# Decay exponents of a gated-memory stage summed by TensorE instead of broadcast through DRAM

### What does this kernel compute?

```python
for t in range(S):
    m_new  = maximum(f_gate[t] + m, i_gate[t])
    f_stab = exp(f_gate[t] + m - m_new)
    i_stab = exp(i_gate[t] - m_new)
    C = f_stab * C + i_stab * outer(v[t], k[t])
    n = f_stab * n + i_stab * k[t]
    y[t] = sigmoid(o_gate[t]) * (C @ q[t]) / maximum(abs(n @ q[t]), 1)
x = moe(y)          # experts' causal attention, top 2 of 4
out = mixer(x)      # token mixing, then channel mixing
```

### Which lines change?

The running sums are made on 48 rows: three copies of the 16, which are then cut into a first bf16 part, the bf16 part of what is left, and the rest. A constant matrix `selx` of zeros and ones, times these rows, puts any head's sum on all 128 partitions or columns in PSUM: TensorE adds the key's and the query's exponent there (`expo`), and ScalarE takes one exponential of the whole tile. A second small product (`egrow`) gives the decay towards the state, in the slot `B6` that `back` also uses; `gb`, `cs`, `gend` and the buffer in DRAM go. In the first two tiles TensorE adds the causal mask too; in the others GpSimd's mask is kept. Scores now use slot `S0` alone and `expo` slot `S1`. The gates are made in four parts, the last two inside VectorE's loop; four of the six sigmoids move into ScalarE's loop; the first weights are loaded later, in the loop; the doubled columns of `xn` are copied by ScalarE (`x_twice`).

```diff
-        order = [("cols", 0)]
+        order = [("expo", 0)]
         for t in range(NT + 3):
             if t < NT:
                 order.append(("scores", t))
-            if t == 0:
-                order.append(("cols", 1))
             if 1 <= t <= NT:
                 order.append(("cell", t - 1))
                 if t - 1 < NS:
                     order.append(("state", t - 1))
+            if t + 1 < NT:
+                order.append(("expo", t + 1))
             if 2 <= t <= NT + 1:
                 order.append(("back", t - 2))
+            if B <= t + 1 < NT:
+                order.append(("egrow", t + 1))
             if t >= 3:
                 order.append(("xT", t - 3))
...
+        SIG_AT = 2
+        GATE_PARTS = [(0, P), (P, 2 * P), (2 * P, 4 * P), (4 * P, S)]
+        GATES_LATE = {1: 2, 4: 3}
+        first_at = {3 + 2 * j: j for j in range(N_FIRST)}
...
-            for j in range(RW):
-                piece_load(pool, j)
...
             def decay(t):
 
-                b, c = seq[t] // CHUNKS, seq[t] % CHUNKS
-                g = gb[t % RG]
...
+                ps = wait_filled(act, ("expo", t))
...
-                for h in range(H):
-                    last = nc.scalar.activation(dec[t % 2][:, h, :], g[:, h, :], ACT.Exp,
-                                                bias=cs[:, c, b * H + h:b * H + h + 1])
-                last.then_inc(dec_ok, 1)
+                nc.scalar.activation(dec[t % 2][:, :, :], ps[:, :].rearrange("p (h t) -> p h t", h=H), ACT.Exp)\
+                    .then_inc(free(("expo", t)), 1)
...
+            decay(0)
             for t in range(NT + 3):
-                if t == 0:
-                    state_decay(0)
-                if t < NT:
-                    decay(t)
+                if t >= 3:
+                    x_twice(t - 3)
                 if 1 <= t <= NT:
                     y_evac(t - 1)
                 if t + 1 < NT:
-                    state_decay(t + 1)
+                    decay(t + 1)
+                if B <= t + 1 < NT:
+                    query_decay(t + 1)
+                if t == SIG_AT:
+                    sigmoids(OG_ORDER[OG_EARLY:])
                 if t >= 3:
                     xT_hi(t - 3)
...
             dve.wait_ge(gates_in, 32)
-            gate_chain(0, 0, P)
-
-            cols_evac(0, 0, 1)
-            gate_chain(1, P, S)
-            cols_evac(1, 1, CHUNKS)
+            gate_chain(*GATE_PARTS[0])
+            gate_chain(*GATE_PARTS[1])
...
+            def expo(t):
+
+                b, c = seq[t] // CHUNKS, seq[t] % CHUNKS
+                cols = slice(c * P, (c + 1) * P)
+                ps = claim(("expo", t))
+                pe.wait_ge(selx_ok, b + 1)
+                pe.wait_ge(parts_ok, 1 + next(k_ for k_, (lo, hi) in enumerate(GATE_PARTS) if hi > c * P))
+                for j in range(2):
+                    bank = slice(512 * j, 512 * (j + 1))
+                    heads = selx[:, b * H * P:(b + 1) * H * P].rearrange("p (a h t) -> p a h t", a=PAIRS, h=2)
+                    nc.tensor.matmul(ps[:, bank], gc_parts[:, 1, cols], heads[:, :, j, :],
+                                     start=True, stop=False, skip_group_check=True)
+                    if t < B:
+                        nc.tensor.matmul(ps[:, bank], causal_b[:, :], ident_b[:, :].unsqueeze(1).to_broadcast([P, PAIRS, P]),
+                                         start=False, stop=False, skip_group_check=True)
+                    for a in range(PAIRS):
+                        h = PAIRS * j + a
+                        at = (b * H + 2 * a + j) * P
+                        last = nc.tensor.matmul(ps[:, h * P:(h + 1) * P], selx[:, at:at + P], gc_parts[:, 0, cols],
+                                                start=False, stop=True, skip_group_check=True)
+                last.then_inc(full(("expo", t)), 1)
+
+            def egrow(t):
+
+                b, c = seq[t] // CHUNKS, seq[t] % CHUNKS
+                ps = claim(("egrow", t))
+                for a in range(PAIRS):
+                    at = (b * H + 2 * a) * P + HALF
+                    last = nc.tensor.matmul(ps[:, a * P:(a + 1) * P], selx[:, at:at + P],
+                                            gc_parts[:, 0, c * P:(c + 1) * P], start=True, stop=True)
+                last.then_inc(full(("egrow", t)), 1)
```

More of the change, by code:

```diff
@@ L75, in mlstm_moe_mixer @@
         zero_b = sb("zero_b", [P, BLK + 1], BF16)
-        warm = sb("warm", [P, 1])
+        warm = sb("warm", [P, 4])
+        sel = sb("sel", [3 * BH, BH], BF16)
+        block1 = sb("block1", [3 * BH, 1])
+        block2 = sb("block2", [3 * BH, 1])
         causal_b = sb("causal_b", [P, P], BF16)
@@ L105, in __call__ @@
             def __call__(self, name, shape, dt=F32):
-                size = 4
+                size = 2 if dt == BF16 else 4
                 for d in shape[1:]:
@@ L124, in mlstm_moe_mixer @@
         main, x_reg, w_reg, tok_reg, raw_reg, wo_reg = regions
-        RA, RG = 4, 2
+        RA = 4
+        GR = 3 * BH
         main.at(0)
@@ L136, in mlstm_moe_mixer @@
                 EARLY = main.pos
-        gb = [tok_reg(f"gb{r}", [P, H, P]) for r in range(RG)]
+        selx = tok_reg("selx", [GR, BH * P], BF16)
+        gc = tok_reg("gc", [GR, 2, S])
+        gc_left = tok_reg("gc_left", [GR, 2, S])
+        gc_cut = tok_reg("gc_cut", [GR, 2, S], BF16)
+        gc_parts = tok_reg("gc_parts", [GR, 2, S], BF16)
         sig = main("sig", [P, NT, D])
@@ L143, in mlstm_moe_mixer @@
         eg = [main(f"eg{r}", [P, PAIRS, P]) for r in range(2)]
-        RE = 4
-        gend = [main(f"gend{r}", [P, PAIRS]) for r in range(RE)]
         RC = 2 * B
@@ L151, in mlstm_moe_mixer @@
         xm = main("xm", [P, D])
[L152 to L157, removed]
+        xn = [main(f"xn{r}", [P, KC * P]) for r in range(2)]
+        prep = [x_reg(nm, [GR, S]) for nm in ("fgs", "brel", "m_run", "alog", "keep_flat")]
+        fgs, brel, m_run, alog, keep_flat = prep
         keep = keep_flat[:, :].rearrange("p (c t) -> p c t", c=CHUNKS)
@@ L362, in mlstm_moe_mixer @@
             kind = key[0]
-            if kind in ("scores", "att") or key in TAIL_LIST:
+            if kind == "att" or key in TAIL_LIST:
                 take(key, ("S0", "S1"))
-            elif kind == "cols":
+            elif kind == "scores":
+                take(key, ("S0",))
+            elif kind == "expo":
+                take(key, ("S1",))
+            elif kind == "egrow":
                 take(key, ("B6",))
@@ L413, in mlstm_moe_mixer @@
         gates_in = sem("gates_in")
-        OG_AHEAD = 3
         OP = 6
+        OG_ORDER = [0, 3, 1, 4, 2, 5]
+        OG_EARLY = 2
         og_in = [sem(f"og_in{r}") for r in range(OP)]
-        g_out = sem("g_out")
+        sel_ok = sem("sel_ok")
+        selx_ok = sem("selx_ok")
         consts = sem("consts")
@@ L421, in mlstm_moe_mixer @@
         vprep = sem("vprep")
-        gcum_ok = sem("gcum_ok")
-        brel_ok = sem("brel_ok")
+        parts_ok = sem("parts_ok")
         sig_ok = sem("sig_ok")
-        dec_ok = sem("dec_ok")
         masked = sem("masked")
-        eg_ok = sem("eg_ok")
-        gend_ok = sem("gend_ok")
         qg_ok = sem("qg_ok")
@@ L433, in mlstm_moe_mixer @@
         xn_ok = sem("xn_ok")
+        xd_ok = sem("xd_ok")
         gstep = sem("gstep")
@@ L453, in mlstm_moe_mixer @@
         tile_in = [sem(f"tile_in{r}") for r in range(RA)]
-        gb_in = [sem(f"gb_in{r}") for r in range(RG)]
         piece_in = [sem(f"piece_in{r}") for r in range(RW)]
@@ L520, in _ @@
         def _(sp):
-            sp.dma_start(fgs[:, :], fg).then_inc(gates_in, 16)
-            sp.dma_start(brel[:, :], ig).then_inc(gates_in, 16)
+            sp.dma_start(fgs[:, :], fg.unsqueeze(0).to_broadcast([3, BH, S])).then_inc(gates_in, 16)
+            sp.dma_start(brel[:, :], ig.unsqueeze(0).to_broadcast([3, BH, S])).then_inc(gates_in, 16)
             def load_qk(t):
@@ L545, in load_kv @@
                 sp.dma_start(vone[r][:, 0:H * HD1], v1[n]).then_inc(tile_in[r], 16)
[L547 to L550, removed]
-                b, c = seq[t] // CHUNKS, seq[t] % CHUNKS
[L552 to L573, removed]
+            for t in range(NT):
+                load_qk(t)
+                load_kv(t)
             for f in range(PHASES):
@@ L608, in piece_lo @@
                 pool.wait_ge(w_lo_ok, j + 1)
-            for j in range(RW):
-                piece_load(pool, j)
+            nc.gpsimd.memset(sel[:, :], 0.0).then_inc(sel_ok, 1)
+            for k_ in range(3):
+                pool.wait_ge(sel_ok, k_ + 1)
+                nc.gpsimd.affine_select(out=sel[:, :], in_=sel[:, :], compare_op=ALU.not_equal, fill=1.0,
+                                        base=-BH * k_, pattern=[[-1, BH]], channel_multiplier=1).then_inc(sel_ok, 1)
             nc.gpsimd.memset(ident[:, :], 0.0).then_inc(vprep, 1)
@@ L623, in _ @@
             nc.gpsimd.tensor_copy(ident_r[:, :], ident[:, :]).then_inc(consts, 1)
-            for j in range(RW):
```

(131 more changed lines are left out.)

21 lines of the change are left out of this document (2 added, 19 removed).

### Where does the old version spend its time?

The page is one execution under the profiler, slowest core; times in us unless marked ns, Lnnn a source line. Parts: engine busy times, 40 slices in busy tenths (PEclk is TensorE's granted clock), DMA queues, the critical chain, the costliest instruction groups (busy, mean ns, idle before and its releaser), DMA issues. The chain is left out here.

```text
span 402.4 us, 7206 instructions
## 1 busy us (share of the span) xinstructions
PE 348.6 (87%) x2712; PEld 310.3 (77%) x2712; DVE 203.6 (51%) x446; ACT 184.5 (46%) x463; POOL 70.7 (18%) x66
## 2 busy tenths in 40 slices
PE   0496866679859899999997798899999999999996
PEld 0385755668848789898886687888998999998996
DVE  7738457455535978768787744462221322232222
ACT  3768758664434776756776542442111111111110
POOL 5236453541000111100053433000000000000000
PEclk9997769686986999999999899999999999999999
DMA  7989666410060412403024220000000100010001
GB/s 241 302 255 233 190 202 177 132 52 3 0 158 0 119 41 44 116 2 78 2 81 113 65 72 27 2 0 2 0 2 0 67 0 0 2 56 11 0 2 65
DMA packets 24482, 29.31 MB, mean 73 GB/s; under 512 B 1664, under 2 KB 20880, under 8 KB 24448
## 3 DMA queue, kind: packets, MB, share of 16 engines
q1 hardware_dynamic: 23248, 25.37, 22.4%
q0 software_dynamic: 336, 1.51, 1.5%
q10 hardware_dynamic: 864, 1.97, 1.4%
HBM read 23.68 MB, written 2.02 MB: 64 GB/s over the span
## 5 line engine op out<-in xcount | busy, mean ns | idle before, releaser
L1495 PE MATMUL psS<-w_ch_hi,rT_lo 128*128 128x320 f32 x144 | 44.5, 309 | 0.0
L1495 PE MATMUL psS<-w_ch_lo,rT_hi 128*128 128x320 f32 x144 | 44.5, 309 | 0.0
L1495 PE MATMUL psS<-w_ch_hi,rT_hi 128*128 128x320 f32 x144 | 44.3, 308 | 0.0
L793 ACT ACTIVATE pr<-psS,negmax 128x768 f32<-128x768 f32 (+5 forms) x48 | 30.1, 637 | 16.4 <-issue 8.7
L1229 DVE SCALAR_TENSOR_TENSOR rT_lo<-psB,rT_hi 128x512 fp32r<-128x512 f32 x18 | 12.4, 691 | 49.0 <-ACT rT_hi L879 49.0
L1229 DVE SCALAR_TENSOR_TENSOR rT_lo<-psBcell,rT_hi 128x512 fp32r<-128x512 f32 x18 | 12.4, 691 | 47.3 <-ACT rT_hi L879 47.3
L1240 PE MATMUL psS<-ks,qs 128*128 128x512 f32 (+3 forms) x128 | 32.9, 386 | 2.1 <-DMA ks<-ks 2.1
L879 ACT ACTIVATE rT_hi<-psBcell 128x512 fp32r<-128x512 f32 x18 | 10.8, 599 | 52.1 <-PE psBcell L1240 52.1
L879 ACT ACTIVATE rT_hi<-psB 128x512 fp32r<-128x512 f32 x18 | 10.8, 599 | 50.5 <-PE psB L1240 50.5
L1099 DVE TENSOR_REDUCE negmax<-psS 128x1 f32<-128x768 f32 (+5 forms) x48 | 27.5, 614 | 8.9 <-PE psS L1390 8.9
L949 DVE TENSOR_TENSOR prb<-psS,dec 128x1024 f32<-128x1024 f32 x12 | 14.7, 1225 | 33.2 <-issue 24.4
(11 more groups left out here) (281 smaller groups left out, 880.9 us busy)
## 6 DMA issues: line engine op xcount, KB each, us to landing
gb<-g_dram SPq DMA_DIRECT2D x12, 512.0 KB, 5.3
kq<-in_k_q SPq DMA_DIRECT2D x24, 160.0 KB
ks<-ks SPq DMA_DIRECT2D x8, 384.0 KB, 4.7
vone<-in_v SPq DMA_DIRECT2D x12, 164.0 KB
sig<-in_og ACTq DMA_DIRECT2D x6, 320.0 KB, 5.1
knat<-in_kn SPq DMA_DIRECT2D x12, 160.0 KB
raw<-in_w_ch SPq DMA_DIRECT2D x6, 320.0 KB, 2.9
out_x<-fin SPq DMA_DIRECT2D x12, 160.0 KB, 1.9
```

Source lines behind the costliest of these rows:

```text
L793: last = nc.scalar.activation(pr[u_ % 2][:, cols], ps[:, cols], ACT.Exp, bias=negmax[:, u_, k_:k_ + 1], accum_out=rowsum[:, u_, k_:k_ + 1])
L1495: last = nc.tensor.matmul(ps[:, 512 * (a % 2):512 * (a % 2) + D], lw, rw, start=(m == 0 and j == 0), stop=(m == CM - 1 and j == 2))
```

### How fast was the old version?

| | before |
|---|---|
| median of 3 runs | 403.38 us |
| profiled execution, its own time | 404.14 us |
| its span | 402.4 us |
| TensorE matmul busy, whole span | 348.6 us (87%) |
| VectorE, ScalarE, GpSimd busy | 203.6, 184.5, 70.7 us |
| bytes moved by DMA | 29.31 MB |
| `gb` broadcasts (12 of them) | 512 KB each |
| first product `prb` starts | 20.95 us |
| last of the `dec` exponentials starts | 94.1 us |

### Faster or slower?

Slower: a run takes 8.3% more time than it did.

The changed kernel takes 436.94 us (median of 4 runs, 436.63 to 438.04) against 403.47 us of the kernel before on the same chip: a ratio of 1.0833, 95% interval 1.0812 to 1.0855, or 33.5 us more. The profiled execution took 438.04 us, its span is 436.3 us.

What follows compares the result with a forecast made beforehand. The prediction took the 12-tile loop to become bound by TensorE; 8.5 us saved at the start, 4 given back and about 0.5 gained in the tiles made 5 us less: 398.5 us, between 388 and 409 us 8 times in 10.

Steps and rivals of the forecast that it cites:

- The first product 8 to 9 us earlier: Start of the loop: first product of scores and decays near 12 us instead of 20.95, saving 8.5 us in the sum.
- A tile near 7.2 us, bound by TensorE: Loop over 12 tiles: old work 4.8 us, new products 1.3, wait 1.2; about 0.5 us gained in the tiles.
- the 1.3 us for the new products: TensorE in each tile: some 20 more bf16 matmuls, estimated to add about 1.3 us.
- The other side: at the low clock 8.5 to 9 us a tile, 410 us: Loop with TensorE's granted clock staying low, as at 0.66: kernel about 410 us; slower than before had chance 0.26.
- A wait of 1.2 us for the normalisation in every tile: TensorE in each tile: waits about 1.2 us, because the query row shares a bank with the transposes back.
- The gate chains and sigmoids give back about 4 us: Inside the loop: two late gate chains on VectorE and the sigmoids moved there cost about 4 us.

### Why was the prediction wrong?

The prediction was 398.5 us; 436.94 were measured. The step that failed is the price of a tile of the first stage. The prediction added it up at TensorE's full clock (4.8 us of old work, 1.3 of new, a wait of 1.2: near 7.2 us). The loop ran at a granted clock of 0.58, and an ordinary tile took 11.15 us.

The main cause: the change made TensorE's own queue the bound of most tiles of the first stage, and TensorE ran there at 1.2 GHz most of the time. Of the 11.15 us 9.9 were its own products, one behind the other, and 1.22 a wait for VectorE's normalisation; six of the nine waits in the loop were no longer than that. With the eight small products that add the query's part of the exponents left out of each tile, a tile at the low clock took 10.30 us.

That the clock is a real part of the loss one run shows. With 20 products a tile whose results nobody reads put into TensorE's wait, the loop's granted clock went from 0.58 to 0.85 and the kernel from 436.94 to 425.62 us, in spite of the added work; two of its last eight tiles took only 7.64 us, about 1.0 of it surplus: the query row (the small product behind the unread ones, which gives the decay towards the state) starts at 91.08 us, and the normalisation that it needs ends at 90.12 (89.63 + 0.49, timeline of that run):

```profile
89.63 0.49 DVE L967 TENSOR_TENSOR xm<-psB,dn 128x320 f32<-128x320 f32 x1
```

It isn't the whole loss. In that run the loop was still 22.8 us longer than in the kernel before (97.70 against 74.88), although its clock was higher (0.85 against 0.78), and the last eight tiles took 9.6 us on average. The kernel before, given as many columns of TensorE work as the change adds, stayed at 402.45 us beside 402.44; its clock rose to 0.91 with these products, which use all 128 rows. In the old order TensorE had room for that many columns at that clock. Whether it had room for the change's own 48-row products, no run shows.

Point by point:

- *The first product 8 to 9 us earlier.* Wrong: it came 1.05 us earlier (20.95 to 19.90). The prediction's sum has no term for the re-shaped loads of the gates; the first gate instruction, at 4.57 us before, now started at 10.78. With the two three-copy loads issued as six plain ones it started at 6.99 us, the first product at 16.11, the kernel took 431.46 us. What holds it from 4.57 to 6.99 is open. The Trainium skill, page "DMA: Bandwidth & Descriptors", section "Rules for kernel authors", says that a leading broadcast of c copies keeps a transfer on at most c of the 16 engines. The late landing of exactly these loads agrees; how many engines they used, no row here shows. The rest of the expected gain went into the steps behind the gates: twelve instructions on VectorE in place of eight (3.9 us to the first parts, against 2.25 before), then about 3 us of exponents at the low clock, and 2 us of scores that wait behind them in TensorE's queue.
- *A tile near 7.2 us, bound by TensorE.* That TensorE would bind the tile was right for most tiles, and the 1.3 us for the new products was right at the high clock (0.97 us for the exponents and 0.33 for the query row, in the run with the unread products; 1.81 and 0.53 at the low clock). The shortest of the last eight tiles in that run took 7.64 us with the surplus, by estimate 6.7 without it (7.64 - 0.96). This is the step that failed: the likeliest case was priced at the full clock, and the loop ran at a granted 0.58.
- *The other side: at the low clock 8.5 to 9 us a tile, 410 us.* The right mechanism with a term mis-sized. At 1.2 GHz TensorE's work alone takes 9.9 us and the wait 1.22 on top, 11.15; by about nine tiles that is some 19 us more than the rival's 9 us a tile allowed. The trace of the kernel before had the price: in a tile with slow scores TensorE works for 7.2 us without a gap (77.00 to 84.22 us, in the fence below), and 3.56 us (exponents, query row and wait) came on top.
- *A wait of 1.2 us for the normalisation in every tile.* Right for six of nine tiles: 1.22 us; the other three waits were 6.50, 2.60 and 2.12 us. With the query row moved behind the next scores the kernel took 430.79 us, 6 us less, but TensorE idled as long (18.75 us in the loop): the waiting turned up at other products, and the gain went with a granted clock of 0.67 in place of 0.58.
- *The gate chains and sigmoids give back about 4 us.* Too small, as far as the waits tell. Behind the first chain TensorE was idle for 6.50 us and behind the second for 2.60, against 1.22 in an ordinary tile, 6.7 us more by estimate; the timeline of the changed kernel shows both at the query row:

```profile
38.88 0.50 PE L1324 MATMUL psB<-gc_parts,selx 48*128 48x128 bf16 x3 [6.50 <-DVE xm L967]
...
71.75 0.61 PE L1324 MATMUL psB<-gc_parts,selx 48*128 48x128 bf16 x4 [2.60 <-DVE xm L967]
```

With the gates' loads split the wait behind the first chain was 1.35 us, so its price depends on what runs around it.

In the old order the length of a tile didn't follow the clock; in most of its tiles TensorE waited for VectorE (`cst`), at the end of a ring through ScalarE, GpSimd and VectorE. The kernel before, timeline of TensorE:

```profile
61.48 1.16 PE L1267 MATMUL psS<-kq 40*128 40x128 f32 x16
...
68.68 1.16 PE L1267 MATMUL psS<-kq 40*128 40x128 f32 x16
...
77.00 0.66 PE L1324 MATMUL psB<-ident,xn 128*128 128x128 f32 x2 [3.04 <-DVE cst L973]
...
77.80 2.08 PE L1267 MATMUL psS<-kq 40*128 40x128 f32 x16
...
83.58 0.64 PE L1315 MATMUL psB<-ident,yT 105*128 105x105 f32 x4
...
84.65 1.16 PE L1267 MATMUL psS<-kq 40*128 40x128 f32 x16
```

From the fast scores at 61.48 us to the next it took 7.20 us, from the fast ones at 68.68 to the next 9.12, from the slow ones at 77.80 only 6.85. The same loop with the extra products took 74.50 us at a granted 0.91, against 74.88 at 0.78. But in the tile from 77.80 TensorE's old work left no gap: with slow scores there was no room in the old order either.

What stays open: the kernel with the unread products is still some 23 us above the kernel before. The late gate chains (VectorE's steps that make the last gates inside the loop), the sigmoids, the weight splits ahead of GpSimd's mask (VectorE waited 16.1 us for the mask in four tiles of the changed kernel) and the surplus of the unread products themselves are the candidates; no run took them apart. With two of the weight splits moved ahead of the loop, and the unread products kept, the kernel took 428.18 us: the waits for the mask fell from 16.1 to 2.9 us, but a third split now ran beside the second gate chain, which took 11.0 us in place of 6.2. No run took the gate chains out. And with the eight exponent products left out, a tile at the low clock gained 0.85 us, but the kernel only 3.1: two tiles, one of them right behind the second chain, kept their length (11.61 and 10.53 us), so TensorE's work isn't the bound there.

### What carries over to other kernels?

Before work goes to an engine with idle time, ask what a step would cost if that engine ran at its slower level and the step stood in the ring: here a loop whose ring avoids TensorE hardly felt its clock, and one bound by TensorE's order paid for it with every product (11.15 us a tile at the low clock; 7.64 at the high one, with 1.0 of surplus in it). Price both levels from rows and weigh them by the granted clock that the stage had, not by the better one. And look for the next bound: with the clock raised, six of the last eight tiles here still took 8.6 us or more. A load that is re-shaped for a new layout is priced anew, too, when the first instruction waits for it.

### What did the runs show of the hardware?

- Being busy didn't lift the clock by itself. In one tile of the changed kernel TensorE worked from 50.36 to 58.92 us without a gap, and the granted clock of the stretch from 50 to 60 us was 0.50. The Trainium skill, page "TensorE: Matmul & The Clock Gate", section "Part 1: The HAM clock gate", says that the low rate is the default and that activity releases it; the two levels agree with the rows (scores of 2.08 and 1.16 us, granted 0.50 and 1.00), but a busy queue of these products wasn't enough here. With 256-column products on all 128 rows in the wait, the loop's granted clock was 0.85 in place of 0.58; with 128- and 512-column products on all 128 rows added to the kernel before, it was 0.91 in place of 0.78. What in them did it, the runs don't tell.
- Products whose results nobody reads, put into TensorE's wait, made a kernel faster by 11.3 us (436.94 to 425.62).
- The granted clock of a profile can miss a fall. With the gates' loads split in six, the windows view grants 1.00 from 30 to 50 us, while the scores at 34.83 and 45.92 us took 2.01 and 2.08 us, as they do at a granted 0.50; the duration of a product that recurs is the safer clock.
- VectorE and GpSimd slow each other: a 48x256 sum on VectorE took 0.42 us alone (in the changed kernel) and 1.87 beside GpSimd's 64x772 difference (with the weight splits moved), and that difference 2.03 us in place of 1.81.
